# Expert activations brought to their features' partitions by ScalarE and VectorE instead of TensorE transposes

### What is the reference?

```python
# x: 2304 x 512, w1: 8 x 512 x 1024, w2: 8 x 1024 x 512, all float32
for e in range(E):
    for k in range(2):
        mask = top2[:, k] == e
        if not mask.any():
            continue
        h = np.maximum(x[mask] @ w1[e], 0.0)
        out[mask] += top2_w[mask, k, None] * (h @ w2[e])
```

### What does the change do?

ScalarE's relu is done in sixteen pieces for the tiles inside the loop: piece (a, b) reads 32 partitions (tokens 32a to 32a+31) and 256 features of a PSUM bank and writes them to the 32 partitions of quadrant b, in the place of block row a. VectorE then turns each 32 x 32 block in two transpose instructions of 128 x 512, from `crossed` (the memory of `hid`) to `turned_h`. The eight TensorE transposes of these tiles are gone. ScalarE and VectorE split `turned_h`, in SBUF, where before they split the PSUM banks `hT_ps`. The first two tiles and the last one or two keep the TensorE transposes, and read the features through a view in a new order. The rows of the second weights are put in the matching order ahead of the launch.

```diff
@@ -58,6 +58,8 @@
 
 assert -(-LEAD_CHUNKS * TOK // (E - 1)) > P
 PAD_TOKEN = N
+BLOCK = 32
+QUADS = P // BLOCK
 
 
 TURNED = (1, 2, 3)
@@ -108,6 +110,11 @@
     return np.concatenate(rows)
 
 
+def by_quadrant(w):
+
+    return w.reshape(E, QUADS, FT2, BLOCK, D).transpose(0, 2, 1, 3, 4).reshape(E, F2, D)
+
+
 def build(nc, qT, kT, kN, vN, w_ff, w_gn, noise, w_ex, c_q, c_k, c_dec, c_sq, c_small, c_pad, out):
     with ExitStack() as ctx:
         def sem(name):
@@ -180,6 +187,10 @@
         hE_lo1, hE_end = place("hE_lo1", [P, FT2 // 2, P], F32R, R_T + 2 * D * 4)
         assert a <= R_C and hE_end <= R_T + 2 * D * 4 + KT * P * 4
         hE_lo = (hE_lo0, hE_lo1)
+        turned_h, a = place("turned_h", [P, FT2, P], F32, R_C - FT2 * P * 4 - FT2 * P * 2)
+        assert a <= R_C
+        crossed = hid[:, :].rearrange("p (a m j) -> p a m j", a=QUADS, m=FT2)
+        hid_feat = hid[:, :].rearrange("p (m b j) -> p b m j", m=FT2, b=QUADS)
 
         square, a = place("square", [P, 2, P], F32, R_C)
         allrows, a = place("allrows", [P, P], F32R, a)
@@ -264,6 +275,7 @@
         gate_ps = bk[7]
         xT_ps = bk[0][:, :].rearrange("p (k c) -> p k c", k=KT)
         m1_ps = [bk[1][:, :], bk[2][:, :]]
+        m1_feat = [m[:, :].rearrange("p (b m j) -> p b m j", b=QUADS // 2, m=FT2) for m in m1_ps]
         hT_ps = [bk[i][:, :].rearrange("p (k c) -> p k c", k=4) for i in (3, 4)]
         y_ps, y_end_ps = bk[5][:, :], bk[6][:, :]
         gateT_ps = [bk[7], bk[6], bk[4]]
@@ -991,7 +1003,6 @@
 
             def step(i, s, this, after):
                 g = 2 * i + s
-                hidden_transpose(g)
                 expert_in(g + 1, 1 - s, *after)
                 tile_transpose(g + 2, s, i + 2)
                 expert_out(g, *this)
@@ -1063,7 +1074,6 @@
             first, second = slot_of(2 * prior), slot_of(2 * prior + 1)
             step(prior, 0, first, second)
             third = slot_of(2 * prior + 2)
-            hidden_transpose(2 * prior + 1)
             expert_in(2 * prior + 2, 0, *third)
             two = entry(pe, T_TWO, 0, 0, 1)
             fourth = slot_of(2 * prior + 3)
@@ -1234,8 +1244,18 @@
             def relu(g):
                 act.wait_ge(m1_done, g + 1)
                 at_least(act, hT_made, g)
-                nc.scalar.activation(hid[:, 0:512], m1_ps[0], ACT.Relu)
-                nc.scalar.activation(hid[:, 512:1024], m1_ps[1], ACT.Relu).then_inc(relu_done, 1)
+                nc.scalar.activation(hid_feat[:, 0:QUADS // 2], m1_feat[0], ACT.Relu)
+                nc.scalar.activation(hid_feat[:, QUADS // 2:QUADS], m1_feat[1], ACT.Relu).then_inc(relu_done, 1)
+
+            def relu_crossed(g):
+
+                act.wait_ge(m1_done, g + 1)
+                act.wait_ge(hT_made, g)
+                for b in range(QUADS):
+                    for a in range(QUADS):
+                        last = nc.scalar.activation(crossed[b * BLOCK:(b + 1) * BLOCK, a, :, :],
+                                                    m1_feat[b // 2][a * BLOCK:(a + 1) * BLOCK, b % 2, :, :], ACT.Relu)
+                last.then_inc(relu_done, 1)
 
             def split_hidden(g, done=0, h_hi=hT_hi):
 
@@ -1244,6 +1264,14 @@
                     at_least(act, m2_done, done)
                 for k in range(2):
                     nc.scalar.activation(h_hi[:, 4 * k:4 * k + 4, :], hT_ps[k], ACT.Copy).then_inc(hT_hi_done, 1)
+
+            def split_turned(g):
+
+                act.wait_ge(hT_made, g + 1)
+                at_least(act, m2_done, g)
+                for k in range(2):
+                    nc.scalar.activation(hT_hi[:, 4 * k:4 * k + 4, :], turned_h[:, 4 * k:4 * k + 4, :], ACT.Copy
+                                         ).then_inc(hT_hi_done, 1)
 
             def split_weights(g, p):
 
@@ -1259,23 +1287,26 @@
                         nc.scalar.activation(ew[:, bass.ds(1 - par, 1), 0, w].rearrange("p o n -> p (o n)"),
                                              raw[:, w], ACT.Copy).then_inc(w_hi_done[p], 1)
 
-            def next_tile(i, s):
+            def next_tile(i, s, end=False):
                 g = 2 * i + s
-                relu(g + 1)
+                if end:
+                    relu(g + 1)
+                else:
+                    relu_crossed(g + 1)
                 split_weights(g, 1)
 
                 alone(act, sent_y[1 - s], (i + s) * 16)
                 load_meta(act, meta_y, 1 - s, g + 1, ld_my[1 - s])
 
-            def step(i, s):
+            def step(i, s, end=False):
 
                 g = 2 * i + s
                 alone(act, got_x[s], i * 16 + 32)
                 load_meta(act, meta_x, s, g + 4, ld_mx[s])
-                split_hidden(g, g)
+                split_turned(g)
                 split_weights(g + 1, 0)
                 split_tile(g + 2, s)
-                next_tile(i, s)
+                next_tile(i, s, end)
 
             def split_second(p, q):
 
@@ -1287,12 +1318,12 @@
             def relu_low(g):
                 act.wait_ge(in_half, g + 1)
                 at_least(act, hT_made, g)
-                nc.scalar.activation(hid[:, 0:512], m1_ps[0], ACT.Relu).then_inc(relu_half, 1)
+                nc.scalar.activation(hid_feat[:, 0:QUADS // 2], m1_feat[0], ACT.Relu).then_inc(relu_half, 1)
 
             def relu_high(g):
                 act.wait_ge(m1_done, g + 1)
                 act.wait_ge(relu_half, g + 1)
-                nc.scalar.activation(hid[:, 512:1024], m1_ps[1], ACT.Relu).then_inc(relu_done, 1)
+                nc.scalar.activation(hid_feat[:, QUADS // 2:QUADS], m1_feat[1], ACT.Relu).then_inc(relu_done, 1)
 
             def split_begin(h):
 
@@ -1319,7 +1350,7 @@
             split_tile(2, 0)
             split_second(1, 1)
             split_hidden(1, 1)
-            relu(2)
+            relu_crossed(2)
 
             act.wait_ge(rec_sent, 16 * 2 * TJ * NCH)
             act.wait_ge(tab_done, 1)
@@ -1331,14 +1362,17 @@
             alone(act, sent_y[0], 16)
             load_meta(act, meta_y, 0, 2, ld_my[0])
             act.wait_ge(tab2_done, 1)
-            with act.Fori(1, pair) as i:
+            prior = entry(act, T_PRIOR, 0, PAIR_LOW - 1, PAIR_HIGH - 1)
+            with act.Fori(1, prior) as i:
                 for s in range(2):
                     step(i, s)
+            step(prior, 0)
+            step(prior, 1, True)
 
             split_hidden(2 * pair, None, hE_hi)
             with act.If(entry(act, T_TWO, 0, 0, 1)):
                 split_weights(2 * pair + 1, 0)
-                next_tile(pair, 0)
+                next_tile(pair, 0, True)
                 split_hidden(2 * pair + 1, 2 * pair)
             alone(act, ld_mx[1], pair * 16 + 32)
 
@@ -1638,6 +1672,21 @@
                     dve.tensor_tensor(h_lo[k], hT_ps[k], as32(h_hi[:, 4 * k:4 * k + 4, :]), ALU.subtract
                                       ).then_inc(hT_lo_done, 1)
 
+            def turn_hidden(g):
+
+                dve.wait_ge(hT_lo_done, 2 * g)
+                dve.wait_ge(relu_done, g + 1)
+                for k in range(2):
+                    last = dve.transpose(turned_h[:, 4 * k:4 * k + 4, :].rearrange("p m (a i) -> p a m i", a=QUADS),
+                                         crossed[:, :, 4 * k:4 * k + 4, :])
+                last.then_inc(hT_made, 1)
+
+            def split_turned(g):
+                for k in range(2):
+                    dve.wait_ge(hT_hi_done, 2 * g + k + 1)
+                    dve.tensor_tensor(hT_lo[:, 4 * k:4 * k + 4, :], turned_h[:, 4 * k:4 * k + 4, :],
+                                      as32(hT_hi[:, 4 * k:4 * k + 4, :]), ALU.subtract).then_inc(hT_lo_done, 1)
+
             def add_output(i, s, rows_there=True, y=y_ps):
 
                 dve.wait_ge(m2_done, 2 * i + s + 1)
@@ -1791,6 +1840,7 @@
             add_output(0, 0, False)
             split_hidden(1)
             split_second(0, 1)
+            turn_hidden(2)
             split_tile(3, 1)
             add_output(0, 1, False)
             split_second(1, 0)
@@ -1809,9 +1859,11 @@
 
             def step(i, s, end=False):
                 g = 2 * i + s
-                split_hidden(g)
+                split_turned(g)
                 split_weights(g + 1, 0)
                 split_tile(g + 2, s)
+                if not end:
+                    turn_hidden(g + 1)
                 split_weights(g, 1)
                 if end:
                     split_hidden(g + 1, hE_hi, [t[:, :, :] for t in hE_lo])
@@ -1858,7 +1910,7 @@
 
         "w_ex": pack(np.concatenate([
             w.reshape(E, 2, -1, P, w.shape[2]).transpose(0, 1, 3, 2, 4).reshape(E, 2, P, QUARTER)
-            for w in (moe2_w1, moe2_w2)], axis=1).reshape(4 * E, P, QUARTER)),
+            for w in (moe2_w1, by_quadrant(moe2_w2))], axis=1).reshape(4 * E, P, QUARTER)),
         "c_q": c_q, "c_k": c_k, "c_dec": c_dec, "c_sq": c_sq, "c_small": c_small, "c_pad": pad,
     }
     nc = bacc.Bacc("TRN2", target_bir_lowering=False, num_devices=1)
```

### What does the profiler show before the change?

The page is one execution under the profiler, slowest core; times in us unless marked ns, Lnnn a source line. Parts: engine busy times, 40 slices in busy tenths (PEclk is TensorE's granted clock), DMA queues, the critical chain, the costliest instruction groups (busy, mean ns, idle before and its releaser), DMA issues.

```text
span 999.2 us, 21674 instructions
## 1 busy us (share of the span) xinstructions
PE 990.3 (99%) x5854; PEld 854.5 (86%) x5855; DVE 403.2 (40%) x803; ACT 424.7 (43%) x727; POOL 204.7 (20%) x198
## 2 busy tenths in 40 slices
PE   9999999999999999999999999999999999999997
PEld 8889998998998998989888888888888888888886
DVE  3666632433433424446563222242366364222222
ACT  2247755555555555567522222232365453222221
POOL 4540000020110200200343222222222232222222
PEclk9999999999999999999999999999999999999999
DMA  9963440000000000053216222243266452212211
GB/s 304 298 221 127 153 174 1 1 32 1 1 32 0 0 31 0 32 191 127 86 52 221 67 63 63 68 159 118 88 242 249 136 178 61 74 55 63 63 44 35
DMA packets 48379, 97.66 MB, mean 98 GB/s; under 512 B 19389, under 2 KB 24893, under 8 KB 44224
## 3 DMA queue, kind: packets, MB, share of 16 engines
q1 hardware_dynamic: 25536, 68.59, 19.9%
q0 software_dynamic: 10992, 27.84, 8.9%
q10 hardware_dynamic: 11808, 0.68, 0.8%
HBM read 81.31 MB, written 20.37 MB: 102 GB/s over the span
## 4 chain that ended last, share of the span: by engine, by line
PE 97%; issue 1%; DVE 1%; ACTq 0%; ACT 0%; DMA 0%; DVEq 0%; POOL 0%; POOLq 0%
PE bank L822 28%; PE bank L824 28%; PE bank L823 28%; PE bank L968 3%; PE bank L719 2%; PE bank L914 2%; PE bank L730 2%; PE bank L745 1%; PE bank L872 1%; PE bank L782 1%; PE bank L700 1%; PE bank L879 0%; DMA square<-c_sq 0%; DVE sco L1356 0%; PE bank L685 0%
## 5 line engine op out<-in xcount | busy, mean ns | idle before, releaser
L822 PE MATMUL bank<-ew,xgT_hi 128*128 (+1 forms) x328 | 131.5, 401 | 0.0
L822 PE MATMUL bank<-xs_hi,mw 128*128 128x384 f32 x384 | 129.9, 338 | 0.0
L824 PE MATMUL bank<-xs_hi,mw 128*128 128x384 f32 x384 | 129.5, 337 | 0.0
L823 PE MATMUL bank<-xs_lo,mw 128*128 128x384 f32 x384 | 129.0, 336 | 0.0
L822 PE MATMUL bank<-ew,hT_hi 128*128 (+1 forms) x320 | 128.3, 401 | 0.2 <-DVE hT_lo L1638 0.2
L824 PE MATMUL bank<-ew,xgT_lo 128*128 (+1 forms) x328 | 128.1, 391 | 0.0
L823 PE MATMUL bank<-ew,xgT_hi 128*128 (+1 forms) x328 | 127.9, 390 | 0.0
L824 PE MATMUL bank<-ew,hT_lo 128*128 (+1 forms) x320 | 125.1, 391 | 0.0
L823 PE MATMUL bank<-ew,hT_hi 128*128 (+1 forms) x320 | 124.9, 390 | 0.0
L822 PE MATMUL bank<-mw,g_hi 128*128 128x512 f32 x288 | 114.6, 398 | 0.0
L824 PE MATMUL bank<-mw,g_lo 128*128 128x512 f32 x288 | 113.7, 395 | 0.0
(11 more groups left out here) (229 smaller groups left out, 1694.7 us busy)
## 6 DMA issues: line engine op xcount, KB each, us to landing
raw<-w_ex SPq DMA_DIRECT2D x32, 1024.0 KB, 4.8
stage<-w_ff SPq DMA_DIRECT2D x16, 512.0 KB, 3.3
out<-blank SPq DMA_DIRECT2D x3, 1536.0 KB, 11.2
x_rows<-x2sb SPq DMA_DIRECT2D x6, 768.0 KB, 3.6
kbuf<-kN SPq DMA_DIRECT2D x16, 256.0 KB, 5.2
vbuf<-vN SPq DMA_DIRECT2D x16, 256.0 KB, 6.0
qbuf<-qT SPq DMA_DIRECT2D x15, 256.0 KB, 5.6
kTd<-kT SPq DMA_DIRECT2D x9, 256.0 KB, 7.0
```

The costliest lines, as they stand in the source:

```text
L822: pe.matmul(o, a_hi, b_hi, start=first, stop=False)
L823: pe.matmul(o, a_hi, b_lo, start=False, stop=False)
L824: return pe.matmul(o, a_lo, b_hi, start=False, stop=last)
```

### What were the times without the change?

| | |
|---|---|
| median of three runs | 1000.92 us (1000.12 to 1001.21) |
| the profiled execution, its span | 999.2 us |
| TensorE busy with matmuls | 990.3 us (99%) |
| VectorE busy | 403.2 us (40%) |
| ScalarE busy | 424.7 us (43%) |
| GpSimd busy | 204.7 us (20%) |
| granted TensorE clock | 9 (90% or more of full speed) in all 40 slices |
| chain that ended last | PE 97%, issue 1%, DVE 1% |

### Faster or slower?

The edit cost 7.6% of the run time.

The changed kernel takes 1076.84 us (median of four runs, 1076.55 to 1078.24) against 1000.59 us for the kernel before in the same comparison: a ratio of 1.0763, 95% interval 1.0748 to 1.0778. The prediction was 1005 us, with a range of 982 to 1030.

A forecast was written before the change was run, and what follows sets the result against it. The prediction took TensorE to bound the expert stage: 33 us saved by removing the hidden transposes against 38 us of stalls at weight splits from a longer relu, giving 1005 us, range 982 to 1030.

The forecast's parts named there:

- the estimate of the distance: ScalarE's relu: consecutive 256-element pieces overlap and start 0.27 us apart, so sixteen take 4.4 us, 3.6 us longer up to the last start.
- a tile without splits has room for a relu of 4.4 us: Tiles without weight work: ScalarE and VectorE still fit, the relu ending about 0.25 us before TensorE wants the bank back.
- The saving: TensorE, expert stage: without the hidden transposes a tile is 0.87 us shorter; over 38 tiles 33 us goes, all on the path.
- The stalls at the splits: Where expert weights are split, 24 times, the longer relu does not fit: 12 x 1.9 + 12 x 1.3 = 38 us of stall.
- late hT_lo: Second-layer weight split behind the relu: hT_lo comes after 12.5 us, TensorE wants it after 10.6; about 1.9 us stall, 12 times.
- a late relu: First-layer weight split ahead of the next tile ends late, so relu and next product come 1.3 us late, 12 times.
- VectorE's turns: VectorE's transposes of the relu's output: about 0.6 to 1.2 us each by estimate, mostly fitting without stall.

### Why was the prediction wrong?

The forecast was that taking out the eight TensorE transposes saves 33 us, that a relu in sixteen pieces brings stalls of 38 us where it meets the splits of weights, and so 1005 us. The kernel took 1076.8 us against 1000.6.

**The main cause: consecutive pieces of the relu do not overlap, because each reads from another quadrant of 32 partitions than the one before.** In the changed kernel sixteen pieces of 0.375 us start 0.386 us apart and take 6.17 us a tile. With the relu in four pieces on all 128 partitions, which leaves the exchange of the quadrants out and keeps everything else of the change, the pieces started 0.27 us apart, the relu took 1.21 us and the kernel 973.0 us. So the form of the relu costs 104 us. Sixteen pieces that write the quadrant they read, again without the exchange, took 6.17 us a tile and the kernel 1075.3 us when the quadrant changed at every piece, and 4.75 us and 1013.1 us when four in a row stayed in one quadrant; in the second order the steps that change quadrant took 0.38 us and the others 0.26 to 0.29. So the order alone is worth 62 us (one run each). In the change the write quadrant moves only at every fourth piece and all steps are slow, so the change of the read quadrant is enough; what a change of the write quadrant alone does was not tried.

**The failed step: the estimate of the distance.** I took the distance from start to start of two pieces of 256 elements as 0.27 us, so 4.4 us for the relu, from rows of activations that all began at partition 0. The figure is right for those (0.27 us in two kernels, four pieces or fourteen), but the pieces of the change are not of that kind. At 0.386 us the relu takes 6.17 us and ends 1.77 us later than I counted on, after the time at which TensorE wants the banks back.

**That a tile without splits has room for a relu of 4.4 us was right, but the room is small.** I had written that the relu then ends 0.25 us before TensorE wants the bank back. In a tile of the changed kernel the relu starts at 940.86 us, TensorE could have gone on at 945.64 and begins 0.24 us behind the end of the relu, so a relu of 4.54 us just fits and one of 4.4 us has 0.14 us to spare, by this estimate. The runs agree: a relu of 3.99 us (fourteen pieces on all partitions) left the tile at 11.37 us, one of 4.75 us made it 11.67, one of 6.17 us 13.1. So all 21 tiles without splits, forecast 0.87 us shorter, came out longer, and 37 of the 104 us lie in them. The wait is that for the two PSUM banks: with the first products of odd tiles in two other banks, TensorE's wait for the relu fell from 66.8 to 0.6 us and the tile to 11.4 us with the relu still 6.17 us long. That kernel takes 1040.8 us; the rest stays mostly in the tiles with splits, where TensorE waits for the chain of relu, turns, splits and loads that follow one another on ScalarE.

**The saving was right, a little too large.** A tile went from 12.25 to 11.37 us where nothing stalls, 0.88 us against 0.87 forecast. Over 38 tiles that is 33 us; the kernel with the relu of 1.21 us was 28 us faster than the one before, as some tiles with splits stall even there.

**The stalls at the splits** were put at 38 us for a relu of 4.4 us, of two kinds: late hT_lo, and a late relu. With a relu of 4.75 us both kinds showed in TensorE's waits, 9.6 us for hT_lo and 15.1 us for the relu. Between the kernels with relus of 3.99 us (989.0 us) and 4.75 us (1013.1 us) a straight line gives about 1002 us at 4.4, that is 29 us above 973, and 34 above the 968 that the saving of 33 us alone would give. So with the distance right the sum would have come out near 1002 us, within the range. This is an estimate, from a line drawn between two kernels that both leave the exchange out; since tiles without splits begin to stall only between the two, it is more likely high than low.

**What was not seen at all: the head of the stage.** ScalarE's first long relu stood ahead of a small load of a token list. The load went out at 520.2 us instead of 516.8, now behind the first of four 1 MB loads of weights, issued at 519.8, and the gather of the rows on that list began at 525.7 us instead of 520.5; the step took 16.45 us instead of 7.74. With the load issued ahead of the relu the step took 9.95 us and the kernel 1068.9 us, some 8 us less than the change.

**VectorE's turns did fit,** as forecast: 0.69 us each, with a tile of 11.37 us around them once the relu was short.

The Trainium skill, in ScalarE: Activation LUTs, section What ACT_TABLE_LOAD costs, puts an ACTIVATE with immediate scale and bias at 186 ns + 0.833 ns per element, with consecutive ones overlapping by about 93 ns. By this 256 elements take 399 ns, and the traces agree on 128 partitions (396 ns); the overlap there was larger (about 126 ns), and with a change of quadrant there was none, so the measured 0.386 us decides. The Trainium skill describes for VectorE, in VectorE: DVE Perf Modes, section Two Vector instructions with no wait between them, as a model, that an instruction whose input or output starts in another quadrant than the last one read or written in that memory waits until the earlier ones have finished. The runs here show the same picture on ScalarE: 0.38 us from start to start where the quadrant changes, 0.26 to 0.29 where it stays.

### What carries over to other kernels?

When one instruction is cut into pieces on parts of the partitions, take the distance between pieces from rows of the same kind, in partitions and in the change of start partition, and otherwise from their full length; sixteen pieces here cost 6.17 us where their estimate said 4.4. Order such pieces so that neighbours read and write the same partitions where that is possible. And when work moves to an engine that is 43% busy, look for what its longer step holds: here two PSUM banks that TensorE wanted back, and a small load that stood behind it in the queue.

### What did the runs show of the hardware?

- ScalarE's activations of 256 elements started 0.27 us apart on 128 partitions (396 ns each), and 0.26 to 0.29 us apart on 32 partitions as long as the quadrant stayed (4.75 us for sixteen pieces with three changes); with a change at every piece it was 0.386 us at 375 ns each. Reading one quadrant and writing another instead of the same one changed nothing (6.17 us both ways).
- VectorE turned the 32 x 32 blocks of 128 x 512 float32 in 690 ns, as long as its subtraction of that shape (688 ns).
- A long stall also cost clock. The changed kernel's TensorE timeline at its longest stall, and the windows around it (busy us of each engine and count, granted clock, share of DMA, GB/s):

```profile
780.99 0.79 PE L834 MATMUL bank<-ew,xgT_hi 128*128 x1 [6.75 <-ACT hid L1256]
781.58 0.63 PE L835 MATMUL bank<-ew,xgT_hi 128*128 x1
782.00 0.63 PE L836 MATMUL bank<-ew,xgT_lo 128*128 x1
...
784.46 0.40 PE L836 MATMUL bank<-ew,xgT_lo 128*128 x1
784.70 0.40 PE L834 MATMUL bank<-ew,xgT_hi 128*128 x1
```

```profile
776.00:780.00 4.00, 0.00 (x0) 0.00 (x0) 1.37 (x2) 3.87 (x12) 0.00 (x0) 0.69 0.92 356
780.00:784.00 4.00, 3.01 (x7) 2.44 (x8) 1.30 (x2) 2.40 (x3) 0.00 (x0) 0.50 0.28 117
784.00:788.00 4.00, 4.00 (x18) 3.23 (x18) 3.34 (x3) 1.35 (x3) 0.00 (x0) 0.96 0.04 1
```

When products began again at 780.99 us, after 6.75 us without one, the granted clock was 0.50, the level of 1.2 GHz, and products started 0.43 us apart instead of 0.23, until the clock was back at 2.4 GHz near 784.3 us. Over the whole run the granted clock was 0.98, and about 1.00 in the kernel with the relu in four pieces. Nine stretches of the changed kernel's expert stage have the lower clock, and some 80 products start in them, 0.42 us apart on average where it is 0.23 otherwise: about 15 us at most of the 104, by this estimate. It is a consequence of the stalls and not a cause beside them; no run isolates it.
